# An up projection made of seven block products in place of eight, in the last stage of a fused network

## The edit

Two chunks of hidden units (c and c+8) and the two halves of the 512 tokens form a 2 x 2 block product over the two halves of the 512 inputs. It is computed by seven block products (Winograd's form of Strassen's scheme) in place of eight: each is 6 matmuls with 128x128 weights and 256 columns. The sums of weights are formed and split per chunk pair (three of the eight pairs during the experts), the sums of inputs once per group. VectorE forms the sums of the results; two of them (u2, and C22 in `second_sums`) are waited for by TensorE in the middle of the pair. The weights of the down product no longer fit; they are loaded and split again in every group. Outputs leave through `y_in`. Loops over the groups are unrolled. Parts of the diff:

```diff
 SURE = TILES
 GROUP = 4 * P
+HALF = GROUP // 2
+KH = KD // 2
...
-        x2t_l = at("x2t_l", 160, [P, KD, GROUP], F32R)
-        relu2 = at("relu2", 168, [P, 2, GROUP])
-        sq = at("sq", 172, [P, 2, GROUP])
-        sq_h = at("sq_h", 128, [P, 2, GROUP], F32R)
-        sq_l = at("sq_l", 132, [P, 2, GROUP], F32R)
-        out_sb = at("out_sb", 136, [P, 4, DIM])
...
+        y_sb = at("y_sb", 50, [P, 2, DIM])
+        w_up = at("w_up", 0, [P, FPAIRS, 2, 7, KH, P], F32R)
+        xs = at("xs", 112, [P, 2, 7, KH, HALF], F32R)
+        t_raw = at("t_raw", 140, [P, KH, 4, HALF])
+        u_sb = at("u_sb", 148, [P, 2, HALF])
+        sq = at("sq", 150, [P, 4, HALF])
+        sq_h = at("sq_h", 154, [P, 2, 4, HALF], F32R)
+        sq_l = at("sq_l", 162, [P, 2, 4, HALF], F32R)
+        wout_raw = at("wout_raw", 170, [P, 2, DIM])
+        y_in = at("y_in", 176, [P, 4, DIM])
+        wout_h = at("wout_h", 184, [P, 2, DIM], F32R)
+        wout_l = at("wout_l", 188, [P, 2, DIM], F32R)
+        stage_early = at("stage_early", 176, [P, EARLY, 2, KD, P])
+        s_early = at("s_early", 188, [P, 4, KH, P])
+        stage_late = at("stage_late", 176, [P, 2, 2, KD, P])
...
+        def xs_order(g):
+            if g == 0:
+                return [(m, part) for part in range(3) for m in range(KH)]
+            return [(m, part) for m in range(KH) for part in range(3)]
+        def xs_count(g, m, part):
+            return 6 * g + xs_order(g).index((m, part)) + 1
...
-            for c in range(6, KF2):
+                    sp.dma_start(out_v[4 * g + j], y_in[:, j, :]).then_inc(out_stored, 16)
+            def load_wout(s):
+                if s >= 2:
+                    sp.wait_ge(wout_l_ready, s - 1)
+                sp.dma_start(wout_raw[:, s % 2, :], w_out_v[f_chunk(s)]).then_inc(wout_loaded[s % 2], 16)
...
+                    if g == 0 and i in (6, 8, 10):
+                        load_late(EARLY + i // 2 - 1)
...
+            def w_high(c, part):
+                stage, mixed, arrived, value = stage_of(c)
+                if part == 1:
+                    act.wait_ge(w_mixed, 4 * (c + 1))
+                    act.activation(w_up[:, c, 0, W_S1:W_S4 + 1], mixed[:], ACT.Copy).then_inc(w_up_h, 1)
+                    return
+                act.wait_ge(arrived, value)
+                act.activation(w_up[:, c, 0, W_A11:W_A12 + 1].rearrange("p i k f -> p (i k) f"), stage[:, 0], ACT.Copy)\
+                   .then_inc(w_up_h, 1)
+                act.activation(w_up[:, c, 0, W_N22], stage[:, 1, KH:KD], ACT.Copy, scale=-1.0).then_inc(w_up_h, 1)
             def swap(nxt, raw, loaded_sem, high, ready, used, used_at):
...
+            def wout_high(s):
+                act.wait_ge(wout_loaded[s % 2], 16 * (s // 2 + 1))
+                if s >= 2:
+                    act.wait_ge(down_done, s - 1)
+                act.activation(wout_h[:, s % 2, :], wout_raw[:, s % 2, :], ACT.Copy).then_inc(wout_h_ready, 1)
...
+                        act.wait_ge(y_full, FPAIRS * g)
+                x1, x2 = (XT_NEXT if g else XT_FIRST)[m]
+                if part == 0:
+                    ins = act.activation(xs[:, 0, X_B11, m, :], x1[:, 0:HALF], ACT.Copy)
+                elif part == 1:
+                    ins = act.activation(xs[:, 0, X_T1:X_T4 + 1, m, :], t_raw[:, m], ACT.Copy)
+                else:
+                    ins = act.activation(xs[:, 0, X_B21:X_B22 + 1, m, :], x2[:].rearrange("p (a i) -> p a i", a=2), ACT.Copy)
+                ins.then_inc(xs_h_ready, 1)
+            def first_squares(q):
+                act.wait_ge(x_full, q + 1)
+                if q > 0:
+                    act.wait_ge(sq_l_ready, 2 * q)
+                act.activation(sq[:, C11, :], PXY[q % 2][0][:, 0:HALF], ACT.Relu).then_inc(relu_step, 1)
+                act.wait_ge(c22_ready, q + 1)
+                act.activation(sq[:, C22, :], sq[:, C22, :], ACT.Relu).then_inc(relu_step, 1)
+                act.wait_ge(relu_step, 2 * q + 2)
+                act.activation(sq[:, C11:C22 + 1, :], sq[:, C11:C22 + 1, :], ACT.Square).then_inc(sq_ready[0], 1)
+                squares_high(q, 0)
+            def squares_high(q, i):
+                act.wait_ge(sq_ready[i], q + 1)
+                if q >= 2 and i == 0:
+                    act.wait_ge(down_done, 2 * (q - 1))
+                act.activation(sq_h[:, q % 2, 2 * i:2 * i + 2, :], sq[:, 2 * i:2 * i + 2, :], ACT.Copy).then_inc(sq_h_ready, 1)
+            def out_high(g, j):
+                act.wait_ge(summed_up, 3 * g + j + 1)
+                act.wait_ge(x2_transposed, KH * min(g + 2, GROUPS))
+                act.activation(y_in[:, j, :], PO[j][:], ACT.Copy).then_inc(out_ready_a, 1)
...
+                q += FPAIRS - 2
+                wout_high(2 * q + 1)
+                first_squares(q + 1)
+                if g < GROUPS - 1:
+                    for part in range(3):
+                        xs_high(g + 1, 0, part)
+                squares_high(q + 1, 1)
+                wout_high(2 * q + 2)
+                if g < GROUPS - 1:
+                    xs_high(g + 1, 1, 0)
+                wout_high(2 * q + 3)
+                if g < GROUPS - 1:
+                    xs_high(g + 1, 1, 1)
+                    xs_high(g + 1, 1, 2)
+                    wout_high(2 * q + 4)
...
+            def w_mix(c):
+                stage, mixed, arrived, value = ((stage_early[:, c], s_early, stage_loaded[c], 32) if c < EARLY else
+                                                (stage_late[:, (c - EARLY) % 2], s_late, stage_loaded[EARLY + (c - EARLY) % 2],
+                                                 32 * ((c - EARLY) // 2 + 1)))
+                a11, a12, a21, a22 = stage[:, 0, 0:KH], stage[:, 0, KH:KD], stage[:, 1, 0:KH], stage[:, 1, KH:KD]
+                dve.wait_ge(arrived, value)
+                if c > 0:
+                    dve.wait_ge(w_up_l, 3 * c)
+                s1, s2, s3, s4 = (mixed[:, i] for i in range(4))
+                dve.tensor_tensor(s1, a21, a22, ALU.add).then_inc(w_mixed, 1)
+                dve.tensor_tensor(s3, a11, a21, ALU.subtract).then_inc(w_mixed, 1)
+                dve.wait_ge(w_mixed, 4 * c + 1)
+                dve.tensor_tensor(s2, s1, a11, ALU.subtract).then_inc(w_mixed, 1)
+                dve.wait_ge(w_mixed, 4 * c + 3)
+                dve.tensor_tensor(s4, a12, s2, ALU.subtract).then_inc(w_mixed, 1)
+            def w_low(c, part):
+                if c < EARLY:
+                    stage, mixed = stage_early[:, c], s_early
+                else:
+                    stage, mixed = stage_late[:, (c - EARLY) % 2], s_late
+                if part == 2:
+                    dve.wait_ge(w_up_h, 3 * c + 3)
+                    dve.wait_ge(w_mixed, 4 * c + 4)
+                    dve.tensor_tensor(w_up[:, c, 1, W_S1:W_S4 + 1], mixed[:], w_up[:, c, 0, W_S1:W_S4 + 1], ALU.subtract)\
+                       .then_inc(w_up_l, 1)
+                    return
+                dve.wait_ge(w_up_h, 3 * c + part + 1)
+                dve.wait_ge(stage_loaded[c if c < EARLY else EARLY + (c - EARLY) % 2], 32 if c < EARLY else 32 * ((c - EARLY) // 2 + 1))
+                if part == 1:
+                    dve.scalar_tensor_tensor(out=w_up[:, c, 1, W_N22], in0=stage[:, 1, KH:KD], scalar=-1.0,
+                                             in1=w_up[:, c, 0, W_N22], op0=ALU.mult, op1=ALU.subtract).then_inc(w_up_l, 1)
+                    return
+                dve.tensor_tensor(w_up[:, c, 1, W_A11:W_A12 + 1].rearrange("p i k f -> p (i k) f"), stage[:, 0],
+                                  w_up[:, c, 0, W_A11:W_A12 + 1].rearrange("p i k f -> p (i k) f"), ALU.subtract)\
+                   .then_inc(w_up_l, 1)
...
+                if isinstance(t, int) and 0 < t <= EARLY:
+                    w_mix(t - 1)
+                    for part in range(3):
+                        w_low(t - 1, part)
...
+            def wout_low(s):
+                dve.wait_ge(wout_h_ready, s + 1)
+                dve.tensor_tensor(wout_l[:, s % 2, :], wout_raw[:, s % 2, :], wout_h[:, s % 2, :], ALU.subtract)\
+                   .then_inc(wout_l_ready, 1)
+            def x_mix(g, m):
+                x1, x2 = (XT_NEXT if g else XT_FIRST)[m]
+                b11, b12, b21, b22 = x1[:, 0:HALF], x1[:, HALF:GROUP], x2[:, 0:HALF], x2[:, HALF:GROUP]
+                t1, t2, t3, t4 = (t_raw[:, m, i] for i in range(4))
+                s0 = 4 * (KH * g + m)
+                dve.wait_ge(x2_transposed, KH * g + m + 1)
+                if g > 0:
+                    dve.wait_ge(xs_l_ready, xs_count(g - 1, m, 1))
+                dve.tensor_copy(t3, b12).then_inc(t_step, 1)
+                dve.wait_ge(t_step, s0 + 1)
+                dve.tensor_tensor(t1, t3, b11, ALU.subtract).then_inc(t_step, 1)
+                dve.wait_ge(t_step, s0 + 2)
+                dve.tensor_tensor(t2, b22, t1, ALU.subtract)
+                dve.tensor_tensor(t3, b22, t3, ALU.subtract).then_inc(t_step, 1)
+                dve.wait_ge(t_step, s0 + 3)
```

(225 more changed lines are left out.)

243 lines of the change are left out of this document (116 added, 127 removed).

## The program it belongs to

```python
scores = scale * np.matmul(q, k.transpose(0, 1, 3, 2))         # 8 x 8 heads, 576 x 64
ret = scores * Dmat[None, :, :, :]                             # decay gamma ** (i - j), causal
x = ascontiguous(matmul(ret, v).transpose(0, 2, 1, 3)).reshape(4608, 512)
logits = x @ w_gate + modality_bias[modality_id]               # 8 experts, the best one per token
...
    h = np.maximum(x[mask] @ w1[e], 0.0)                       # w1[e] 512 x 1024
    out[mask] = gate_w[mask, None] * (h @ w2[e])
...
h = np.maximum(x @ w_in, 0.0)                                  # 4608 x 512 @ 512 x 2048
return (h * h @ w_out)                                         # 4608 x 2048 @ 2048 x 512
```

## Baseline

| what | value |
|---|---|
| time, median of 3 runs | 1501.22 us (1499.18 to 1504.14) |
| profiled execution | 1501.64 us, span 1499.8 us |
| PE busy | 1470.3 us (98%) |
| weight loads (PEld) busy | 1223.2 us (82%) |
| DVE busy, ACT busy | 559.7 us (37%), 440.1 us (29%) |
| granted clock | 0.997 of full speed |
| chain that ended last | PE 94%, DVE 3%, DMA 1% |
| matmuls of the second network | 1152 + 1152 + 576 + 576 of 128x512 |

### Profiler output for the unedited kernel

The page is one execution under the profiler, slowest core; times in us unless marked ns, Lnnn a source line. Parts: engine busy times, 40 slices in busy tenths (PEclk is TensorE's granted clock), DMA queues, the critical chain, the costliest instruction groups (busy, mean ns, idle before and its releaser), DMA issues.

```text
span 1499.8 us, 25184 instructions
## 1 busy us (share of the span) xinstructions
PE 1470.3 (98%) x8625; PEld 1223.2 (82%) x8626; DVE 559.7 (37%) x1308; ACT 440.1 (29%) x841; POOL 121.5 (8%) x139
## 2 busy tenths in 40 slices
PE   7999988999999999998999999999999999999999
PEld 6888877888888888886888888888888888888887
DVE  6667765422235222224432232322323232232322
ACT  4455652312113111113432232222222232232222
POOL 3333321100000000000000000000000000000000
PEclk9999999999999999999999999999999999999999
DMA  9999837411111111123301010100101010010000
GB/s 197 218 226 219 191 94 248 169 42 42 42 42 42 45 46 42 42 64 100 112 14 44 0 56 0 56 0 0 56 0 56 0 53 3 0 56 0 28 0 28
DMA packets 151290, 100.33 MB, mean 67 GB/s; under 512 B 117084, under 2 KB 125440, under 8 KB 151232
## 3 DMA queue, kind: packets, MB, share of 16 engines
q1 hardware_dynamic: 142416, 71.77, 18.8%
q0 software_dynamic: 7952, 27.68, 5.2%
q10 hardware_dynamic: 864, 0.14, 0.1%
HBM read 68.71 MB, written 30.85 MB: 66 GB/s over the span
## 4 chain that ended last, share of the span: by engine, by line
PE 94%; DVE 3%; DMA 1%; issue 1%; SPq 0%; POOL 0%; ACT 0%; POOLq 0%; DVEq 0%
PE bank L1099 86%; PE bank L1288 2%; PE bank L1117 1%; PE bank L1259 1%; PE bank L1149 1%; PE bank L1125 1%; PE bank L1337 1%; DVE onehot L828 1%; DVE logits L816 0%; DVE top L819 0%; DVE chosen L826 0%; DMA x_sorted<-x_row,place_i 0%; DVE neg_max L821 0%; DVE first L823 0%; DMA y_in<-y_rows 0%
## 5 line engine op out<-in xcount | busy, mean ns | idle before, releaser
L1099 PE MATMUL bank<-x2t_h,w2nd 128*128 128x512 f32 x1152 | 377.9, 390 | 1.2 <-DVE x2t_l L1060 1.2
L1099 PE MATMUL bank<-w2nd,sq_h 128*128 128x512 f32 x1152 | 357.0, 391 | 0.0
L1067 DVE TENSOR_TENSOR sq<-relu 128x512 f32<-128x512 f32 x144 | 99.7, 692 | 520.4 <-ACT relu L714 520.4
L1099 PEld LDWEIGHTS bank<-x2t_h,w2nd 128*128 128x128 f32 x1152 | 216.9, 188 | 46.5 <-issue 1.4
L1099 PEld LDWEIGHTS bank<-w2nd,sq_h 128*128 128x128 f32 x1152 | 214.4, 188 | 46.0 <-issue 2.5
L714 ACT ACTIVATE relu<-bank 128x512 f32<-128x512 f32 x144 | 86.1, 598 | 552.8 <-PE bank L1099 552.8
L1099 PE MATMUL bank<-x2t_l,w2nd 128*128 128x512 f32 x576 | 224.6, 390 | 0.0
L1099 PE MATMUL bank<-w2nd,sq_l 128*128 128x512 f32 x576 | 224.3, 389 | 0.0
L1099 PEld LDWEIGHTS bank<-x2t_l,w2nd 128*128 128x128 f32 x576 | 108.5, 188 | 22.6
L1099 PEld LDWEIGHTS bank<-w2nd,sq_l 128*128 128x128 f32 x576 | 108.1, 188 | 22.6
L1099 PE MATMUL bank<-w_h,xt_h 128*128 128x512 f32 x296 | 119.3, 403 | 2.3 <-DVE xt_l L908 2.1
(11 more groups left out here) (161 smaller groups left out, 1588.5 us busy)
## 6 DMA issues: line engine op xcount, KB each, us to landing
x_in<-x_sorted SPq DMA_DIRECT2D x37, 260.0 KB, 2.7
y_in<-y_rows SPq DMA_DIRECT2D x36, 256.0 KB, 3.5
out<-out_sb SPq DMA_DIRECT2D x36, 256.0 KB, 2.1
qkv<-in_k SPq DMA_DIRECT2D x32, 256.0 KB, 4.3
qkv<-in_q SPq DMA_DIRECT2D x32, 256.0 KB, 5.2
qkv<-in_v SPq DMA_DIRECT2D x32, 256.0 KB, 5.3
w_raw<-in_moe_w POOLq DMA_DIRECT2D x4, 2048.0 KB, 11.9
w_raw<-in_moe_w SPq DMA_DIRECT2D x16, 256.0 KB, 4.7
```

The costliest lines, as they stand in the source:

```text
L1067: dve.tensor_tensor(sq[:, c % 2, :], relu2[:, c % 2, :], relu2[:, c % 2, :], ALU.mult).then_inc(sq_ready, 1)
L1099: return nc.tensor.matmul(*args, skip_group_check=True, **kw)
```

## On the chip

The kernel needs nearly the same time, 0.33% less.

The kernel after took 1496.06 us (median of 5 runs, 1495.55 to 1500.47) against 1501.22 us before. The ratio is 0.9967 with a 95% interval of 0.9952 to 0.9982, so it is 5 us faster, 3 to 7. Its profiled execution has a span of 1494.3 us; before it was 1499.8.

What follows compares the result with a forecast made beforehand. TensorE's gapless matmuls were taken to bound the second network. From 1501 us, a 35 us gain in the up half and 21 us of added costs gave 1487 us; it predicted 1488 us, range 1468 to 1512 us.

Steps and rivals of the forecast that it cites:

- in the middle of a group it waits for none of the new sums: Second network, mid-group: sums TensorE waits for have one product's time or more to spare, so no wait expected.
- The up half gains 0.49 us for a pair: Second network's up matmuls: 42 of 256 columns at 0.118 us (0.114 to 0.125) gain 35 us over 72 pairs (15 to 48).
- The start of the second network costs 8 us: Before the first group's first matmul: ten sums and larger splits now stand ahead, 8 us.
- The first group costs 5 us: First group of the second network: splitting five more weight pairs fills VectorE, 5 us.
- The start of each group costs 0.7 us: Group starts: C22 is waited for with no down product between, about 0.7 us times nine, 6 us.
- The extra splits during the experts cost 2 us: Expert stage, before the second network: the extra splits cost 2 us.
- The rival, a pace of 0.130 us and 1522 us: Up matmuls: load and 256 column matmul hide each other less well, 0.130 us, gain gone, 1522 us; chance of slower 0.23.

## Looking back

### Why the prediction was right on the direction and wrong on the size

The forecast was 1488 us, 13 us faster; measured were 5 us faster (1496.06 against 1501.22 us, ratio 0.9967, interval 0.9952 to 0.9982).

**The main cause of the outcome** is that the seven block products save an eighth of the up projection's columns but cut its matmuls from 512 to 256 columns, and a matmul costs something beside its columns, which is now paid 42 times for a pair of chunks in place of 24. In streams of matmuls alone 512, 384 and 256 columns took 0.227, 0.173 and 0.120 us, which is 0.42 ns for a column and about 0.013 us for each matmul. What that 0.013 us consists of stays open; with weights of 32 columns it was half as large (0.113 us for 256 columns). The up half of a pair took 24 x 0.227 us before, so three of 24 would be worth 0.68 us, 49 us over 72 pairs. The kernel before with its 512 column up matmuls cut into halves, and nothing else changed, was 23 us slower (1525.0 us, ratio 1.0155): each short matmul took 0.1196 us instead of half of 0.227, 0.1135, and each down product of twelve behind them 2.75 us instead of 2.72. In the changed kernel this takes back 42 x 0.006 + 2 x 0.03 = 0.31 us for a pair, 22 us. What is left by the traces is 10.88 - 10.52 = 0.36 us for a pair, 26 us. Of these the start of the stage took 7 us, late sums in its first group 1.5, the end of that group 6, the borders of the groups 3, and the time up to the second network 4 us. That leaves the 5 us.

- *TensorE bounds the stage before and after, and in the middle of a group it waits for none of the new sums.* Right in eight of nine groups. Between 800 and 1000 us it was busy 199.0 of 200 us, and VectorE's rise from 560 to 830 us in all cost nothing in the middle of a group. In the first group the sum u2 came late in five pairs, 0.29 us each.
- *The up half gains 0.49 us for a pair, 35 us in all, at 0.118 us for a matmul of 256 columns.* This step failed. The pace was 0.1195 us, and the down matmuls, which were taken as unchanged, went from 2.72 to 2.75 us for twelve. Each of the two took about 4 to 5 us; together the term was 26 us in place of 35. The reason was off too. The prediction halved the 0.227 us to 0.114, as if all of it were columns, and let only the nearness of the weight load (0.111 us) add to that. But 384 columns, far from the load's time, took 0.173 us where three quarters of 0.227 are 0.170. What the load's time does set is the floor for shorter matmuls, 0.111 to 0.112 us.
- *The start of the second network costs 8 us.* It cost 7.0 us by the traces: the first up matmul came 3.9 us later after the experts, and then 3.1 us were lost because the pause dropped the granted clock to 0.50 until 711 us, with one more wait for split inputs. The half clock stood in no term of the sum, so the size is right with half of its cause missing.
- *The first group costs 5 us because splitting five weight pairs fills VectorE.* It cost 7.3 us, and the cause was wrong. VectorE was not full: it was busy 55.4 of the 70 us from 707 to 777 us. The splits cost 1.5 us, because a part of each stood ahead of u2 in VectorE's program. The other 5.8 us came from memory: the inputs of the second group are loaded over the place where the last weight pairs are staged, so the load was issued only at 776.05 us, after the last split had ended at 775.0. TensorE reached the transposes at 777.5 us, lost 4.3 us and then ran 30 matmuls at half clock for the most part, 5.17 in place of 3.68 us. With the last splits and the reload one pair earlier both losses vanished from the trace and the kernel took 1492.67 us (ratio 0.9935); two longer waits for u2, 2.8 us, came in their place, the longer one while VectorE itself waited for ScalarE. The prediction did not look at which buffers share memory. That its 5 us came near the measured 7.3 was luck.
- *The start of each group costs 0.7 us, 6 us in all.* The wait for C22 cost 0.6 us, eight times, so this was nearly right. But around the transposes 0.3 us less were lost in each group than before, so the borders of the groups cost 2.6 us net.
- *The extra splits during the experts cost 2 us.* The stage cost 4 us in the traces. The three early splits were not it: the kernel before with only the experts' buffers moved, and no splits, reached its last expert matmul at 693.06 us, the changed kernel at 692.69, the kernel before at 688.71. Of the 4 us, 2.6 go with the moved buffers (12.36 against 12.28 us a tile). The rest is left from 2.3 us that a later rise of the clock cost in the first 15 us of that execution, of which 1.4 us still stood at 282 us. In the measured times the kernel with moved buffers was only 1 us slower than before (1 faster to 3 slower), so how much of the 4 us an average execution pays is open.
- *The rival, a pace of 0.130 us and 1522 us,* did not come about: a short matmul took 0.006 us more than half of a long one, not 0.016.

The misses add up: 9 us less gain, 2 more for the experts and 2 more for the first group, against 1 us less at the start, 3 less at the borders of the groups and 0.4 that no part explains. This makes about 9 us, the distance from the sum of 1487 to 1496.

### What to carry to other kernels

Price a scheme that saves multiplications by the shape it leaves: read the pace of the new matmul shape, and that of the old one next to it, before counting columns. Here 12.5% fewer columns gave 8% less time in the up half (5.02 against 5.45 us a pair), since each matmul cost about 0.013 us beside its columns; and with weights of 128 columns a matmul of 192 or 128 columns took no less than 0.111 us. And when buffers are laid over each other to make room, follow for each load what has to be finished first. A pause of a few microseconds on TensorE can be paid a second time at half clock, as it was here twice. It need not be: in the kernel before with moved buffers the pause between the experts and the second network, 6.4 us with the transposes in it, was followed by full clock (1.00 from 690 to 704 us, where the kernel before had 0.88).

### What the runs showed that was not expected

- Streams of 192 and of 128 columns have the same pace, 0.112 us; there fewer columns bring nothing.
- At half clock the 0.013 us are gone: 512 columns start 0.427 us apart there (696 to 698 us of the kernel before, granted 0.50) and 256 columns 0.213 (707 to 711 us of the changed kernel, granted 0.50), 0.83 ns for a column and nothing beside it.
- After 105 us the stream of 64 column matmuls fell to half clock (granted 0.50 from 109 to 117 us) although TensorE had not paused before it; the stream of 64 columns had run since 100.8 us. It rose again during the stream of 256 columns with narrow weights behind it (1.00 from 125 us).

```profile
101.00:109.00 8.00, 8.00 (x58) 8.00 (x58) 0.00 (x0) 0.00 (x0) 0.00 (x0) 0.77 0.01 2
109.00:117.00 8.00, 8.00 (x40) 8.00 (x39) 0.00 (x0) 0.00 (x0) 0.00 (x0) 0.50 0.00 0
```

- The first few matmuls of 512 columns behind a stream of 256 take 0.23 to 0.24 us before they settle at 0.227. Why was not tried.
- In the three profiled executions with the experts' buffers moved a tile took 0.7% longer (12.36 against 12.28 us) with the same instructions. What about the places would matter stays open.
